# Start addresses of the matmul operands in an attention and two-MoE kernel, moved to multiples of 512 bytes

## The chip, the cores and the metric

The kernel runs on one core of a Trainium2 chip (trn2). The metric is the time of the whole program on the device, in microseconds. The kernel before takes 1743.55 us, the median of three runs (1741.39 to 1744.86). All arithmetic is float32. Matmuls of the two expert stages take float32r operands, which hold fewer bits, so the kernel splits each float32 operand into a rounded part ("hi") and the rest ("lo") and adds three products.

## The reference

Inputs are q, k and v of shape (2, 8, 768, 64), and the weights of two mixtures of experts over 1536 tokens of width 512.

```python
scores = scale * np.matmul(q, k.transpose(0, 1, 3, 2)) + bias      # ALiBi slopes by distance
scores = np.where(is_global | is_local, scores, -1e9)              # 8 global keys, 96 local ones
a = softmax(scores);  x = np.matmul(a, v)                          # -> (1536, 512)
# first mixture, 8 experts, hidden width 1024
P = np.exp(x @ w_gate - max)
for _ in range(8):
    P /= P.sum(1, keepdims=True) + 1e-9
    P /= P.sum(0, keepdims=True) + 1e-9
    P *= N / E
for e in range(8): out += P[:, e:e+1] * (np.maximum(x @ w1[e], 0.0) @ w2[e])
# second mixture, 4 experts, on the first one's output, with given weights
p = domain_probs / (domain_probs.sum(-1, keepdims=True) + 1e-9)
for e in range(4): out += p[:, e:e+1] * (np.maximum(x @ w1[e], 0.0) @ w2[e])
```

## The kernel before

Attention runs first, in units of two heads by 128 queries; after the first ten units its steps are slotted between the matmuls of the first expert. Then come eleven more experts (twelve in all, `expert_tensor` from line 894), the same program for each. An expert works through three blocks of 512 tokens (the first expert's first block is taken as two of 256). In a block there are two kinds of work on TensorE:

- the hidden layer, for 8 slices f of the hidden width and 4 slices k of the model width, into `h_ps`. `products` (line 861) issues three matmuls for each (f, k), lines 864 to 866. The moving operand is 512 tokens of `x_hi` or `x_lo`, the stationary one is 128 columns of `w1_hi` or `w1_lo`. That is 96 matmuls in a block. ScalarE then writes relu(h) rounded to `h_hi` (line 945) and VectorE the rest to `h_lo` (line 969);
- the output layer, for 4 groups of 128 tokens and 8 slices f, into `y_ps`, by the same three lines. The moving operand is 512 columns of `w2_hi` or `w2_lo`, the stationary one is 128 tokens of `h_hi` or `h_lo`. That is 96 matmuls as well. VectorE adds the result to `acc` (line 999).

Each matmul has its own load of the stationary operand (LDWEIGHTS, 128 float32 in each partition, 512 bytes); TensorE loads the next one while the present matmul streams. Meanwhile weights come by DMA into `stage`, ScalarE rounds them (line 846) and GpSimd computes the rest (line 859).

SBUF buffers are laid out in the order in which `sb(...)` is called, one behind the other, each rounded up to 32 bytes per partition. In front of them lie the scratch of the DMA descriptors (16384 bytes per partition by default) and four small constants (128 bytes). So the first buffer, `x_hi` (line 77), begins at byte 16512 of the partition, which is 128 more than a multiple of 512. `x_lo`, `w1_hi`, `w1_lo`, `w2_hi`, `w2_lo`, the split queries and keys (`q_parts`, `k_hi`, `k_lo`) and `stage` follow, all whole multiples of 512 bytes long, so all of them begin at 128 over a multiple of 512, and so does every 128-column slice of theirs that a matmul takes. Behind `stage` come `ident` and `ones` and then small tiles (`wg`, `wg_parts`, `gate`, `mix` and others, lines 94 to 108), whose odd lengths add up. The buffers after them, `h_hi` and `h_lo` (line 168), `v_sb`, `p_sb`, `pt_sb` and `table` begin at 352 over a multiple of 512; `acc`, `q_sb` and `k_sb` at 416.

| operand | where | bytes over a multiple of 512, before | after |
|---|---|---|---|
| `x_hi`, `x_lo` | hidden layer and logits, moving | 128 | 0 |
| `w1_hi`, `w1_lo` | hidden layer, stationary | 128 | 0 |
| `w2_hi`, `w2_lo` | output layer, moving | 128 | 0 |
| `h_hi`, `h_lo` | output layer, stationary | 352 | 0 |
| `k_hi`, `k_lo`, `q_parts` | split scores, moving and stationary | 128 | 0 |
| `v_sb`, `p_sb`, `pt_sb` | attention, float32 | 352 | 0 |
| `wg_parts` (slice k) | logits, stationary | 256 + 64 k | 128 + 64 k |
| `q_sb`, `k_sb`, `acc` | attention, transposes, float32 | 416 | 288 |

Of the kernel before, what the change touches and what calls it, by code (L numbers as in the profile page):

```python
# [8 lines left out]
F32R = mybir.dt.float32r  # L9
# [3 lines left out]
P = 128  # L13
BLOCK = 512
GLOBALS = 16
WINDOW = 256
FIRST = GLOBALS + P
# [7 lines left out]
def fused_attention_moe(nc, q_tiles, k_windows, v_windows, q_twice, k_twice, keys, values, n_global, n_local, w_gate,  # L25
# [11 lines left out]
    HEADS, D, FF = 2 * PAIRS, w1a.shape[1], w1a.shape[2]  # L37
# [3 lines left out]
    KC, FC = D // P, FF // P  # L41
    NB, NT = TOKENS // BLOCK, BLOCK // P
    TT = TOKENS // P
    HALF = PAIRS // 2
# [21 lines left out]
    with ExitStack() as ctx:  # L66
        def sb(name, shape, dt=F32):
            return ctx.enter_context(nc.sbuf_tensor(name, shape, dt))
# [5 lines left out]
            return ctx.enter_context(nc.semaphore(name))  # L74


        x_hi = sb("x_hi", [P, KC, TOKENS], F32R)
        x_lo = sb("x_lo", [P, KC, TOKENS], F32R)
        w1_hi = sb("w1_hi", [P, KC, FF], F32R)
# [3 lines left out]
        with ExitStack() as between:  # L83
# [3 lines left out]
                            for name, n in (("k_raw", WINDOW), ("q_raw", P)))  # L87
            k_hi, k_lo, q_parts = ([between.enter_context(nc.sbuf_tensor(f"{name}{i}", [P, 2, n], F32R))
                                    for i in range(2)]
                                   for name, n in (("k_hi", WINDOW), ("k_lo", WINDOW), ("q_parts", P)))  # L90
        stage = sb("stage", [P, KC, FF])
        ident = sb("ident", [P, P])
        ones = sb("ones", [P, P])
        wg = sb("wg", [P, KC, E1])
# [11 lines left out]
        limits = sb("limits", [P, 4])  # L106
        tests = sb("tests", [1, 8])
        windowed = sb("windowed", [1, 1], I32)

        s_ps = [psum(f"s_ps{i}", [P, 512]) for i in range(2)]
        pt_ps = psum("pt_ps", [P, 2, 2, P])
# [51 lines left out]
        x2_hi_done = sem("x2_hi_done")  # L165
        x2_done = sem("x2_done")

        h_hi = sb("h_hi", [P, FC, BLOCK], F32R)
        h_lo = sb("h_lo", [P, FC, BLOCK], F32R)


        v_sb = [sb(f"v_sb{i}", [P, 2, HALF * P]) for i in range(2)]
        p_sb = [sb(f"p_sb{i}", [P, 2, WINDOW]) for i in range(2)]
        pt_sb = [sb(f"pt_sb{i}", [P, 2, 2, P]) for i in range(2)]
        table = sb("table", [P, HEADS, 2 * FIRST])
        neg_max = sb("neg_max", [P, 2, 2])
        sums = sb("sums", [P, 2, 2])

# [1186 lines left out]
```

## Time and profile before

| | |
|---|---|
| median of three runs | 1743.55 us (1741.39 to 1744.86) |
| span of the profiled execution, first to last instruction | 1739.1 us |
| TensorE busy with matmuls | 1716.3 us, 99% of the span |
| TensorE weight loads | 1392.3 us, 80% (they overlap the matmuls) |
| VectorE, ScalarE, GpSimd busy | 27%, 21%, 16% |
| matmul records of the hidden layer, output layer | 3552, 3456 |

The profile gives the span of the profiled execution but not its time on the device; the median of the runs is 4.4 us over the span, and this is taken for what lies around it. A matmul's duration in the profile (some 390 ns) overlaps with that of the next one, so the rate of the matmuls is read from the distance between their starts, not from their durations.

### The profile page before, as it was taken

Reading aid. Unit: us, or ns where it says so; the run is one execution under the profiler, and the core shown is the slowest. Engines: PE = TensorE matmul, PEld = TensorE weight load, DVE = VectorE, ACT = ScalarE, POOL = GpSimd, SP = SyncE. Lnnn points to the kernel's source line nnn. Section 1 sums busy time; section 2 is a strip of 40 time slices with the busy share of each in tenths; the row PEclk is TensorE's granted clock in tenths of the full one; section 3 lists DMA queues with packets and bytes.
Section 4 is the critical chain, followed back from the end, with each engine's and each line's share of the span. In section 5 each row is a group of like instructions: output and inputs, shape, how many; then the busy total and the mean of one; then the engine's idle time right before and its main releaser. Section 6 shows DMA issues by size and latency. Waiting matters only on the chain.

```text
span 1739.1 us, 19844 instructions
## 1 busy us (share of the span) xinstructions
PE 1716.3 (99%) x7895; PEld 1392.3 (80%) x7895; DVE 475.2 (27%) x996; ACT 362.6 (21%) x691; POOL 282.4 (16%) x167
## 2 busy tenths in 40 slices
PE   7999989999999999999999999999999999999999
PEld 5887767888888888888888888888888888888887
DVE  7777453222111111111111111222111111111111
ACT  4655311111111111112112112112112102112110
POOL 3334122012013003004004004003003102102100
PEclk8999999999999999999999999999999999999999
DMA  5433211002002003003003003002002101101000
GB/s 168 133 119 118 83 49 50 1 14 83 0 5 91 0 0 96 0 0 96 0 0 96 0 0 97 1 1 73 25 0 60 38 1 49 48 0 48 24 24 24
DMA packets 42740, 74.68 MB, mean 43 GB/s; under 512 B 5824, under 2 KB 18112, under 8 KB 42688
## 3 DMA queue, kind: packets, MB, share of 16 engines
q1 hardware_dynamic: 41600, 71.88, 13.0%
q10 hardware_dynamic: 1088, 2.10, 0.4%
q8 instruction: 33, 0.54, 0.1%
q14 instruction: 19, 0.16, 0.0%
HBM read 70.82 MB, written 3.15 MB: 43 GB/s over the span
## 4 chain that ended last, share of the span: by engine, by line
PE 97%; DVE 1%; issue 0%; DMA 0%; SPq 0%; ACT 0%; DVEq 0%
PE y_ps L864 15%; PE y_ps L865 15%; PE y_ps L866 15%; PE h_ps L864 15%; PE h_ps L866 15%; PE h_ps L865 15%; PE x_ps L600 2%; PE pt_ps L583 1%; PE s_ps L569 1%; PE s_ps L266 1%; PE s_ps L1043 0%; DMA q_sb<-q_tiles 0%; DVE acc L495 0%; DVE sums L489 0%; DVE p_sb L480 0%
## 5 line engine op out<-in xcount | busy, mean ns | idle before, releaser
L864 PE MATMUL h_ps<-x_hi,w_hi 128*128 128x512 f32 (+1 forms) x1184 | 458.1, 387 | 3.3 <-issue 3.3
L864 PE MATMUL y_ps<-w_hi,h_hi 128*128 128x512 f32 x1152 | 457.9, 397 | 0.0
L865 PE MATMUL y_ps<-w_lo,h_hi 128*128 128x512 f32 x1152 | 456.0, 396 | 0.0
L866 PE MATMUL y_ps<-w_hi,h_lo 128*128 128x512 f32 x1152 | 455.6, 395 | 0.0
L866 PE MATMUL h_ps<-x_hi,w_lo 128*128 128x512 f32 (+1 forms) x1184 | 454.5, 384 | 0.0
L865 PE MATMUL h_ps<-x_lo,w_hi 128*128 128x512 f32 (+1 forms) x1184 | 454.1, 384 | 0.0
L945 ACT ACTIVATE h_hi<-h_ps 128x512 fp32r<-128x512 f32 (+1 forms) x296 | 173.4, 586 | 1255.4 <-PE h_ps L866 1255.4
L859 POOL TENSOR_TENSOR w_lo<-stage,w_hi 128x1024 fp32r<-128x1024 f32 x96 | 229.2, 2404 | 1249.0 <-ACT w_hi L846 1248.8
L969 DVE SCALAR_TENSOR_TENSOR h_lo<-h_ps,h_hi 128x512 fp32r<-128x512 f32 (+1 forms) x296 | 200.3, 677 | 573.9 <-ACT h_hi L945 573.6
L864 PEld LDWEIGHTS h_ps<-x_hi,w_hi 128*128 128x128 f32 x1184 | 222.7, 188 | 46.6 <-issue 3.4
L866 PEld LDWEIGHTS y_ps<-w_hi,h_lo 128*128 128x128 f32 x1152 | 216.5, 188 | 53.0
L865 PEld LDWEIGHTS y_ps<-w_lo,h_hi 128*128 128x128 f32 x1152 | 216.6, 188 | 52.0
L864 PEld LDWEIGHTS y_ps<-w_hi,h_hi 128*128 128x128 f32 x1152 | 216.6, 188 | 51.9
L866 PEld LDWEIGHTS h_ps<-x_hi,w_lo 128*128 128x128 f32 x1184 | 222.6, 188 | 43.9
L865 PEld LDWEIGHTS h_ps<-x_lo,w_hi 128*128 128x128 f32 x1184 | 222.8, 188 | 42.9
L999 DVE SCALAR_TENSOR_TENSOR acc<-y_ps,gate,acc 128x512 f32<-128x512 f32 x84 | 63.1, 751 | 342.2 <-PE y_ps L866 341.7
L846 ACT ACTIVATE w_hi<-stage 128x1024 fp32r<-128x1024 f32 x94 | 95.5, 1052 | 0.0
L999 DVE SCALAR_TENSOR_TENSOR acc<-y_ps,mix,acc 128x512 f32<-128x512 f32 x36 | 27.0, 750 | 171.2 <-PE y_ps L866 171.2
L523 ACT ACTIVATE p_sb<-p_sb,neg_max 128x256 f32<-128x256 f32 (+1 forms) x88 | 42.6, 486 | 12.5 <-DVE neg_max L480 12.1
L600 PE MATMUL x_ps<-pt_sb,v_sb 128*64 128x128 f32 (+1 forms) x384 | 40.0, 291 | 0.0
L600 PEld LDWEIGHTS x_ps<-pt_sb,v_sb 128*64 128x64 f32 (+1 forms) x384 | 23.6, 137 | 17.0 <-issue 14.9
L536 ACT ACTIVATE pt_sb<-pt_ps 128x512 f32<-128x512 f32 x40 | 23.9, 598 | 51.2 <-PE pt_ps L583 51.2
(112 smaller groups left out, 496.3 us busy)
## 6 DMA issues: line engine op xcount, KB each, us to landing
stage<-moe_w SPq DMA_DIRECT2D x92, 512.0 KB, 3.9
v_sb<-v_windows SPq DMA_DIRECT2D x24, 256.0 KB, 3.3
k_raw<-k_twice SPq DMA_DIRECT2D x24, 256.0 KB, 2.7
k_sb<-k_windows SPq DMA_DIRECT2D x12, 256.0 KB, 2.8
q_raw<-q_twice SPq DMA_DIRECT2D x24, 128.0 KB, 3.0
result<-acc SPq DMA_DIRECT2D x12, 256.0 KB, 2.0
stage<-moe_w ACTq DMA_DIRECT2D x4, 512.0 KB, 4.8
q_sb<-q_tiles SPq DMA_DIRECT2D x24, 64.0 KB, 3.4
```

The costliest lines, as they stand in the source:

```text
L266: mm = pe.matmul(s_ps[u % 2][:, par * WINDOW:(par + 1) * WINDOW], q_parts[i % 2][:, par, :], k[i % 2][:, par, :], start=(k is k_hi), stop= ...
L523: act.activation(p, p, ACT.Exp, bias=neg_max[:, u % 2, par:par + 1], scale=-1.0, accum_out=sums[:, u % 2, par:par + 1]).then_inc(exp_done, 1)
L536: act.activation(pt[:, :, :, :], pt_ps[:, :, :, :], ACT.Copy).then_inc(turn_copied, 1)
L600: mm = pe.matmul(x_ps[par * HD:(par + 1) * HD, hp, :], v_sb[s % 2][0:n, c, h * HD:(h + 1) * HD], pt_sb[u % 2][0:n, c, par, :], start=(c == ...
L846: act.activation(hi, raw, ACT.Copy).then_inc(w_hi_done, 1)
L859: pool.tensor_tensor(lo, raw, hi.bitcast(F32), ALU.subtract).then_inc(w_done, 1)
L864: pe.matmul(dst, w_hi, m_hi, start=first, stop=False)
L865: pe.matmul(dst, w_hi, m_lo, start=False, stop=False)
L866: return pe.matmul(dst, w_lo, m_hi, start=False, stop=last)
L945: act.activation(h_hi[:, f, cols], h_ps[f % 2][:, 0:tokens], ACT.Relu).then_inc(h_hi_done, 1)
L969: dve.scalar_tensor_tensor(h_lo[:, f, cols], h_ps[f % 2][:, 0:tokens], 0.0, h_hi[:, f, cols].bitcast(F32), ALU.max, ALU.subtract).then_inc ...
L999: dve.scalar_tensor_tensor(acc_tile(m), y, weight, acc_tile(m), ALU.mult, ALU.add).then_inc(y_done, 1)
```

## The change

It moves buffers and changes nothing else: each engine carries out the same instructions in the same order. The scratch in front is set to 4096 bytes, a pad of 384 bytes (`consts_to_512`) follows the constants, and `h_hi`, `h_lo`, `v_sb`, `p_sb`, `pt_sb` and `table` are allocated ahead of the small tiles and no longer behind them. `x_hi` now begins at 4608, which is 9 times 512; the table above has what follows for the others.

```diff
+        sb("consts_to_512", [P, 96])
         x_hi = sb("x_hi", [P, KC, TOKENS], F32R)
...
         stage = sb("stage", [P, KC, FF])
+        h_hi = sb("h_hi", [P, FC, BLOCK], F32R)
+        h_lo = sb("h_lo", [P, FC, BLOCK], F32R)
+
+
+        v_sb = [sb(f"v_sb{i}", [P, 2, HALF * P]) for i in range(2)]
+        p_sb = [sb(f"p_sb{i}", [P, 2, WINDOW]) for i in range(2)]
+        pt_sb = [sb(f"pt_sb{i}", [P, 2, 2, P]) for i in range(2)]
+        table = sb("table", [P, HEADS, 2 * FIRST])
         ident = sb("ident", [P, P])
...
-        h_hi = sb("h_hi", [P, FC, BLOCK], F32R)
-        h_lo = sb("h_lo", [P, FC, BLOCK], F32R)
-
-
-        v_sb = [sb(f"v_sb{i}", [P, 2, HALF * P]) for i in range(2)]
-        p_sb = [sb(f"p_sb{i}", [P, 2, WINDOW]) for i in range(2)]
-        pt_sb = [sb(f"pt_sb{i}", [P, 2, 2, P]) for i in range(2)]
-        table = sb("table", [P, HEADS, 2 * FIRST])
...
-    nc = bacc.Bacc("TRN2", target_bir_lowering=False, num_devices=1)
+    nc = bacc.Bacc("TRN2", target_bir_lowering=False, num_devices=1, dynamic_dma_scratch_size=4096)
```

## Rows read from the trace of the kernel before

**Rows 1.** The page's chain of work that ended last, share of the span.
```profile
PE 97%; DVE 1%; issue 0%; DMA 0%; SPq 0%; ACT 0%; DVEq 0%
```
**Rows 2.** Stretches: us, busy us (instructions) by engine, granted clock, DMA share, GB/s.
```profile
250.00:1110.00 860.00, 856.72 (x3721) 698.44 (x3721) 178.75 (x283) 140.19 (x204) 124.46 (x52) 1.00 0.10 32
1140.00:1700.00 560.00, 560.00 (x2452) 456.74 (x2451) 111.93 (x158) 93.11 (x139) 76.40 (x32) 1.00 0.09 30
```
**Rows 3.** PE, order of time: start us, us, line; a hidden run's start, y's start.
```profile
1470.33 0.39 PE L866 MATMUL y_ps<-w_hi,h_lo 128*128 128x512 f32 x1
1470.56 0.39 PE L864 MATMUL h_ps<-x_hi,w_hi 128*128 128x512 f32 x1
1470.78 0.39 PE L865 MATMUL h_ps<-x_lo,w_hi 128*128 128x512 f32 x1
...
1492.09 0.40 PE L866 MATMUL h_ps<-x_hi,w_lo 128*128 128x512 f32 x1
1492.33 0.39 PE L864 MATMUL y_ps<-w_hi,h_hi 128*128 128x512 f32 x1
```
**Rows 4.** PE, order of time: the end of that y run and the next hidden run's start.
```profile
1514.49 0.39 PE L866 MATMUL y_ps<-w_hi,h_lo 128*128 128x512 f32 x1
1514.72 0.39 PE L864 MATMUL h_ps<-x_hi,w_hi 128*128 128x512 f32 x1
```
**Rows 5.** PE, order of time: the ends of that hidden run and of the output run behind it.
```profile
1536.25 0.40 PE L866 MATMUL h_ps<-x_hi,w_lo 128*128 128x512 f32 x1
1536.48 0.40 PE L864 MATMUL y_ps<-w_hi,h_hi 128*128 128x512 f32 x1
...
1558.65 0.39 PE L866 MATMUL y_ps<-w_hi,h_lo 128*128 128x512 f32 x1
1558.88 0.39 PE L864 MATMUL h_ps<-x_hi,w_hi 128*128 128x512 f32 x1
```
**Rows 6.** Groups by line and form: count, busy us, mean ns, idle before them.
```profile
L864 PE MATMUL y_ps<-w_hi,h_hi 128*128 128x512 f32 x1152 | 457.9, 397 | 0.0
L864 PE MATMUL h_ps<-x_hi,w_hi 128*128 128x512 f32 x1120 | 438.4, 391 | 3.3 <-issue 3.3
L864 PE MATMUL h_ps<-x_hi,w_hi 128*128 128x256 f32 x64 | 19.6, 307 | 0.0
L864 PEld LDWEIGHTS h_ps<-x_hi,w_hi 128*128 128x128 f32 x1184 | 222.7, 188 | 46.6 <-issue 3.4
L864 PEld LDWEIGHTS y_ps<-w_hi,h_hi 128*128 128x128 f32 x1152 | 216.6, 188 | 51.9
```
**Rows 7.** PE, order of time: the logits, whose stationary operand is `wg_parts`.
```profile
204.18 0.40 PE L1043 MATMUL s_ps<-x_lo,wg_parts 128*128 128x512 f32 x1
204.41 0.40 PE L1043 MATMUL s_ps<-x_hi,wg_parts 128*128 128x512 f32 x1
...
205.58 0.39 PE L1043 MATMUL s_ps<-x_lo,wg_parts 128*128 128x512 f32 x1
205.81 0.39 PE L864 MATMUL y_ps<-w_hi,h_hi 128*128 128x512 f32 x1
```
**Rows 8.** PE, order of time: split scores of 256 columns.
```profile
138.03 0.28 PE L266 MATMUL s_ps<-k_lo,q_parts 128*128 128x256 f32 x1
138.15 0.28 PE L266 MATMUL s_ps<-k_hi,q_parts 128*128 128x256 f32 x1
138.27 0.28 PE L266 MATMUL s_ps<-k_lo,q_parts 128*128 128x256 f32 x1
138.39 0.60 PE L583 MATMUL pt_ps<-ident,p_sb 128*128 128x128 f32 x4
```
**Rows 9.** Groups by line on ScalarE, VectorE and GpSimd that feed or drain TensorE.
```profile
L945 ACT ACTIVATE h_hi<-h_ps 128x512 fp32r<-128x512 f32 (+1 forms) x296 | 173.4, 586 | 1255.4 <-PE h_ps L866 1255.4
L859 POOL TENSOR_TENSOR w_lo<-stage,w_hi 128x1024 fp32r<-128x1024 f32 x96 | 229.2, 2404 | 1249.0 <-ACT w_hi L846 1248.8
L969 DVE SCALAR_TENSOR_TENSOR h_lo<-h_ps,h_hi 128x512 fp32r<-128x512 f32 (+1 forms) x296 | 200.3, 677 | 573.9 <-ACT h_hi L945 573.6
L999 DVE SCALAR_TENSOR_TENSOR acc<-y_ps,gate,acc 128x512 f32<-128x512 f32 x84 | 63.1, 751 | 342.2 <-PE y_ps L866 341.7
```

## The prediction, made before the changed kernel ran

> **What bounds the kernel now.** I read the chain of work that ended last first: 97% of the span is TensorE [rows 1]. The stretches say the same from another side: in 1420 of the span's 1739 us TensorE is busy for all but 3 us, at a granted clock of 1.00, which is the higher level, 2.4 GHz [rows 2]. The other engines wait for it: ScalarE 1255 us for the hidden layer's matmuls, GpSimd 1249 us [rows 9]. So the time is the number of matmuls times the distance between their starts, and only that distance can bring or cost anything much. It is not the duration in the groups by line (391 and 397 ns), since matmuls overlap [rows 6].
>
> The distance is read from the order of time. A hidden run of 96 matmuls begins at 1470.56 and the output run behind it at 1492.33: 21.77 us, 226.8 ns for each [rows 3]. The output run begins at 1492.33, and the next hidden run at 1514.72: 22.39 us, 233.2 ns [rows 3, 4]. The next pair of runs gives 21.76 and 22.40 us [rows 4, 5]; over both pairs it is 226.7 and 233.3 ns. At 2.4 GHz 512 columns are 213.3 ns, so each hidden matmul has 13.4 ns over its columns and each output matmul 20.0 ns. Both have the same shape, the same type, the same three source lines, and neither waits for another engine.
>
> What differs? Not the moving operand: `x` and `w2` both begin at 128 over a multiple of 512. The stationary one does: `w1` at 128, `h` at 352. Three rows point to it.
> - The distance changes with the load that runs under a matmul, not with that matmul. From the last hidden matmul to the first output matmul, under which `h_hi` is loaded, it is 1492.33 - 1492.09, 240 ns as the view rounds; from the last output matmul to the first hidden one, under which `w1_hi` is loaded, it is 230 ns [rows 3, 4]. Rounded to 10 ns these two are weak each, but both go that way.
> - The logits have the same moving `x` as the hidden layer, and a stationary operand at 256 to 448 over a multiple of 512. From 204.18 to 205.81 there are seven distances, 232.9 ns each: the output layer's figure, with the hidden layer's moving operand [rows 7].
> - Split scores of 256 columns, moving and stationary both at 128, are 120 ns apart (138.03 to 138.39, three distances) [rows 8]. 256 columns are 106.7 ns; the rest is 13.3 ns, as in the hidden layer. So the excess belongs to a load and not to a column, and a pair at equal offsets has 13.3 ns again.
>
> So in this trace a stationary operand at the same offset within 512 bytes as the moving one costs about 13.4 ns a matmul, and one at a different offset (by 128, 192, 224, 256 or 320 bytes) about 20. The load is 188 ns long in both kinds [rows 6]; the cost is in how it and the stream get along.
>
> **The change part by part.** The instructions and their order stay; only addresses move.
> - *Output layer.* Moving and stationary go to offset 0, both the same, as is now so in the hidden layer. Each distance falls from 233.3 to the hidden run's 226.7 ns, by 6.6 ns (the view's rounding of 0.01 us leaves 0.1 to 0.2 ns of it open). There are three lines of 1152 records [rows 6], 3456: 22.8 us. All of it lies on the path, for nothing else ends late there.
> - *Hidden layer.* Both operands go from 128 to 0. If only the distance between the two offsets counts, nothing changes: 3552 loads (three lines of 1120 and of 64) [rows 6] by 0 ns. The trace has no pair at 0, so this is bounded from both sides: upwards by the worst offset seen, 6.6 ns a load or +23.4 us; downwards by the columns alone, 13.4 ns or -48 us. I take 0, since three sets of operands at unlike absolute offsets cost the same 20 ns, and the two with equal offsets the same 13.4.
> - *Logits.* `wg_parts` moves to 128 to 320, moving `x` to 0: still unequal. 24 matmuls by at most 6.6 ns either way: 0.2 us; zero taken.
> - *Split scores.* Equal before and after: 96 matmuls at most 6.6 ns slower or 13.3 ns faster each, -1.3 to +0.6 us; zero taken.
> - *float32 matmuls of attention, and transposes.* `v_sb`, `p_sb`, `pt_sb` go from 352 to 0, `q_sb`, `k_sb` and `acc` from 416 to 288. They are about 770 of 7895 records, and most run while the first 200 us wait in turn for VectorE, ScalarE and TensorE. Nearest row: 6.6 ns a load, for some 800 of them, -5 to +5 us at the very ends; zero taken.
> - *ScalarE, VectorE, GpSimd, DMA.* Their operands move as well. A hidden group of 12 matmuls takes 2.7 us, and ScalarE's 0.59 and VectorE's 0.68 us behind it are hidden under the next group [rows 9]; VectorE's 0.75 us stands against 24 output matmuls, 5.4 us after the change. GpSimd's eight pieces are 19 us of an expert's 132. Even 10% on any of these would stay covered. The smaller scratch holds descriptors that this kernel's queues (SyncE's and ScalarE's) would have to want; the DMA share is 0.10 [rows 2], and a late stage load has tens of us of room.
>
> The sum: 1739.1 - 22.8 = 1716.3 us of span, and with the 4.4 us around it 1720.7. Against the median of 1743.55 it is 1720.7 as well, 1.3% less. What is late next is TensorE again.
>
> **A rule that speaks against this.** The operands' offsets should not matter at all by the Trainium skill: "TensorE: Matmul & The Clock Gate", Step-by-step, holds that the engine has two independent SBUF read ports, and that loading the next weights does not take bandwidth from the running matmul; "SBUF — State Buffer", Who interferes with whom, says that PE never waits on anyone. By it the sum would be 0. The rows disagree so far: a distance that follows the operand being loaded, 232.9 against 226.7 ns with one and the same moving operand [rows 3, 4, 7]. The first of these pages (Back-to-back issue gap) also gives 512 columns 2.5 ns over the columns, 215.8 ns; at that rate for all 7008 loads, as an estimate, the kernel would be about 100 us shorter.
>
> **The rivals.**
> - *Offset 0 is better than equality alone.* A load of 512 bytes that begins at a multiple of 512 touches one such piece, and any other two; if this is part of the 13.4 ns, the hidden layer gains as well. At the most the whole excess goes in both: 3456 x 20.0 + 3552 x 13.4 = 117 us, 1627; half of the hidden layer's excess from both is 7008 x 6.7 = 47 us more than forecast, 1674. For it: the trace has no load at 0, and the excess of 13.4 has no other cause that I can name. Against it: `w1` at 128 and the split scores at 128 both have it, whereas a split into two pieces is just as true of the operands at 20, so the number of pieces explains nothing seen so far. Chance 0.14.
> - *Only part of the gain,* say because the pattern of three products (`w_hi` is streamed twice, for `h_hi` and `h_lo`) falls into another rhythm than the hidden layer's: between 1725 and 1741. Chance 0.06.
> - *It is not the offset* (or the rule above holds): the 6.6 ns belong to something else in `h_hi`, such as its being written by ScalarE a few us before. The logits speak against it, since `wg_parts` is written once by VectorE and is slow too. Time 1743.5. That the change doesn't do what it says is near to this: `wg_parts`, `acc`, `q_sb` and `k_sb` stay off a multiple of 512, but the four buffers that carry 7008 loads are all on one. Chance 0.10.
> - *Slower.* The offset of the stationary operand alone decides, and 128 is the good one: of the offsets seen, 128 has 13.4 ns, and 256 to 448 have 20; 0 is the neighbour of 448 in a row of 512. Then the output layer stays at 233.3 ns and the hidden layer rises to it: +3552 x 6.6 = 23.4 us, 1767. It decides as soon as the absolute offset counts for more than the difference of the two. Against it: it needs the 128 bytes of the constants to have hit the good place by luck, while equality needs no luck, since both operands got the same shift. Chance 0.10.
>
> **How the numbers follow.** Forecast 0.60, 1716 to 1725 by the rounding of the distances and the attention's small terms. A range that holds 8 in 10 has to take in the partial gain (0.06), no change (0.10) and the nearest third of the deeper gain (0.05): 1705 to 1748. It leaves out most of the deeper gain and the slower case. Some 0.2%, 3.5 us, is about what a measurement of this kernel can tell from no change. Faster: 0.60 + 0.14 + 0.06 = 0.80; same 0.10; slower 0.10.
>
> **What would show it.** In the trace of the changed kernel an output run of 96 matmuls should take 21.8 us and no longer 22.4, and a hidden run 21.8 as before; the mean duration of the `y_ps` groups should fall from 397 to the 389 to 391 of `h_ps`; TensorE still at a granted clock of 1.00, with over 99% of the later span busy. Logits should still be some 233 ns apart. A hidden run of 22.4 us would mean the slower rival, one clearly under 21.7 the deeper one, and an output run still at 22.4 that the offset is not the cause. The forecast is wrong in its base if the hidden run moves at all.

## The result and the profile after

| | before | after |
|---|---|---|
| median | 1744.20 us (1741.39 to 1744.97, 4 runs) | 1719.83 us (1719.45 to 1720.66, 4 runs) |
| span of the profiled execution | 1739.1 us | 1717.7 us |
| ratio | | 0.9866, 95% interval 0.9854 to 0.9877 |

The kernel is 1.3% faster. The forecast was 1720.7 us. The 33 further runs of the kernel before, beside the experiments below, have medians of 1742.86 to 1743.59 us.

The order of time on TensorE answers to [rows 3, 4]: the start of a hidden run, the start of the output run behind it, and the start of the next hidden run (start us, duration us).

```profile
1452.98 0.39 PE L863 MATMUL h_ps<-x_hi,w_hi 128*128 128x512 f32 x1
...
1474.51 0.39 PE L865 MATMUL h_ps<-x_hi,w_lo 128*128 128x512 f32 x1
1474.74 0.39 PE L863 MATMUL y_ps<-w_hi,h_hi 128*128 128x512 f32 x1
...
1496.27 0.39 PE L865 MATMUL y_ps<-w_hi,h_lo 128*128 128x512 f32 x1
1496.50 0.39 PE L863 MATMUL h_ps<-x_hi,w_hi 128*128 128x512 f32 x1
```

The hidden run takes 21.76 us, as before, and the output run 21.76 in place of 22.39. The same holds throughout: from 300 us on, all 31 output runs of the trace of before take 22.39 us and all 31 of the changed kernel 21.76. Both kinds now stand at 226.7 ns a matmul. The page's groups by line answer to [rows 6]; here the hidden groups hold both of their forms, and the line numbers are one less:

```profile
L863 PE MATMUL h_ps<-x_hi,w_hi 128*128 128x512 f32 (+1 forms) x1184 | 457.7, 387 | 3.7 <-issue 2.9
L863 PE MATMUL y_ps<-w_hi,h_hi 128*128 128x512 f32 x1152 | 451.1, 392 | 0.0
L863 PEld LDWEIGHTS h_ps<-x_hi,w_hi 128*128 128x128 f32 x1184 | 222.5, 188 | 47.1 <-issue 3.1
L863 PEld LDWEIGHTS y_ps<-w_hi,h_hi 128*128 128x128 f32 x1152 | 216.9, 188 | 44.4
```

The output group's mean went from 397 to 392 ns, where the prediction named 389 to 391; on the two other lines of `products` it is 390. The hidden group, both forms together, has 387 ns before and after. The loads are 188 ns long as before, so a load's own duration tells nothing of all this. The stretches answer to [rows 2]:

```profile
250.00:1110.00 860.00, 857.10 (x3783) 709.51 (x3782) 183.62 (x290) 143.46 (x210) 124.14 (x52) 1.00 0.10 32
1140.00:1700.00 560.00, 560.00 (x2487) 463.87 (x2487) 114.73 (x163) 96.42 (x144) 76.22 (x32) 1.00 0.09 30
```

TensorE is as busy as before and its clock the same; in the same 1420 us it gets through 6270 matmuls and no longer 6173. A busy share of 99% was true of both kernels and hid the whole gain. The logits, whose pairs of offsets have the same differences as before, stay at their distance: seven of them between 204.46 and 206.09, 232.9 ns each, the figure of [rows 7].

```profile
204.46 0.40 PE L1042 MATMUL s_ps<-x_lo,wg_parts 128*128 128x512 f32 x1
...
206.09 0.40 PE L863 MATMUL y_ps<-w_hi,h_hi 128*128 128x512 f32 x1
```

### The profile page after: what moved, and what is told of

Its sections match the earlier page's. It is cut to its first block, busy times and chain, and to the rows that moved or that the text cites. A ratio compares the mean times of both kernels' runs of the same rounds, so it can differ in the third digit from the quotient of the medians.

```text
span 1717.7 us, 19844 instructions
## 1 busy us (share of the span) xinstructions
PE 1695.2 (99%) x7895; PEld 1393.8 (81%) x7895; DVE 474.2 (28%) x996; ACT 362.8 (21%) x691; POOL 281.9 (16%) x167
## 4 chain that ended last, share of the span: by engine, by line
PE 97%; DVE 2%; issue 0%; ACT 0%; DMA 0%; SPq 0%; DVEq 0%; ACTq 0%
PE h_ps L863 15%; PE y_ps L863 15%; PE h_ps L864 15%; PE h_ps L865 15%; PE y_ps L864 15%; PE y_ps L865 15%; PE x_ps L599 2%; PE pt_ps L582 1%; PE s_ps L568 1%; PE s_ps L265 1%; PE s_ps L1042 0%; DVE p_sb L479 0%; DMA q_sb<-q_tiles 0%; DVE sums L488 0%; PE s_ps L1177 0%
## 5 line engine op out<-in xcount | busy, mean ns | idle before, releaser
L863 PE MATMUL y_ps<-w_hi,h_hi 128*128 128x512 f32 x1152 | 451.1, 392 | 0.0
L865 PE MATMUL y_ps<-w_hi,h_lo 128*128 128x512 f32 x1152 | 449.3, 390 | 0.0
L864 PE MATMUL y_ps<-w_lo,h_hi 128*128 128x512 f32 x1152 | 449.2, 390 | 0.0
L944 ACT ACTIVATE h_hi<-h_ps 128x512 fp32r<-128x512 f32 (+1 forms) x296 | 173.3, 586 | 1234.4 <-PE h_ps L865 1234.3
```

The costliest lines, as they stand in the source:

```text
L863: pe.matmul(dst, w_hi, m_hi, start=first, stop=False)
L864: pe.matmul(dst, w_hi, m_lo, start=False, stop=False)
L865: return pe.matmul(dst, w_lo, m_hi, start=False, stop=last)
L944: act.activation(h_hi[:, f, cols], h_ps[f % 2][:, 0:tokens], ACT.Relu).then_inc(h_hi_done, 1)
```

## The experiments

**1. Offsets alone.** A kernel of nothing but matmuls, each source line with a pair of offsets of its own, first the moving operand's, then the stationary one's, in bytes (the comments give the kernel's line):

```diff
+            for _ in range(REPEATS): mm = pe.matmul(*at(0, 0), start=True, stop=True)      # line 60
+            for _ in range(REPEATS): mm = pe.matmul(*at(0, 32), start=True, stop=True)     # line 61
...
+            for _ in range(REPEATS): mm = pe.matmul(*at(0, 224), start=True, stop=True)    # line 67
+            for _ in range(REPEATS): mm = pe.matmul(*at(0, 256), start=True, stop=True)    # line 68
...
+            for _ in range(REPEATS): mm = pe.matmul(*at(224, 224), start=True, stop=True)  # line 76
...
+            for _ in range(REPEATS): mm = pe.matmul(*at(224, 128), start=True, stop=True)  # line 89
```

> This kernel leaves out the whole computation but for copies: it measures the disputed cost by itself. 61 source lines hold 36 matmuls each (float32r, 512 columns, 128-column loads, no other engine at work), every line with its own offset of the moving and of the stationary operand, in bytes over a multiple of 512. Read the last 24 distances of each line. Theory 1 (the difference of the two offsets, taken within 512 bytes, decides): 226.7 ns where it is 0, at moving offset 0 and at 224 alike, and 233.3 where it is 128, 192, 224, 256 or 320; the second sweep (moving at 224) repeats the first one as a function of the difference. Theory 2 (the stationary operand's own offset decides, 0 and 128 good, 256 to 448 bad): the line with moving at 224 and stationary at 128 (difference 416) has 226.7, that with both at 224 to 480 has 233.3, and moving the moving operand alone changes nothing. Theory 3 (the excess belongs to the load): with 256 and 128 columns the excess over the columns stays 13.3 and 20 ns. Differences that no kernel has had so far (32, 64, 96, 352 to 480, and 4 to 16 bytes) are open: a place under 226.7 would show that something is left to gain.

Its order of time on TensorE, the first matmul of some lines (36 matmuls lie between a line's start and the next one's):

```profile
34.74 0.39 PE L61 MATMUL ps<-move,still 128*128 128x512 f32 x1
43.13 0.40 PE L62 MATMUL ps<-move,still 128*128 128x512 f32 x1
...
84.95 0.40 PE L67 MATMUL ps<-move,still 128*128 128x512 f32 x1
93.35 0.39 PE L68 MATMUL ps<-move,still 128*128 128x512 f32 x1
101.52 0.39 PE L69 MATMUL ps<-move,still 128*128 128x512 f32 x1
...
160.14 0.39 PE L76 MATMUL ps<-move,still 128*128 128x512 f32 x1
168.33 0.39 PE L77 MATMUL ps<-move,still 128*128 128x512 f32 x1
...
268.69 0.40 PE L89 MATMUL ps<-move,still 128*128 128x512 f32 x1
277.09 0.39 PE L90 MATMUL ps<-move,still 128*128 128x512 f32 x1
```

A line has 36 matmuls. Line 61 (difference 32) takes 8.39 us and line 67 (224) 8.40, which is 233 ns a matmul. Line 68 (difference 256) takes 8.17 us, 227 ns. Line 76, with both operands at 224, takes 8.19; line 89 (moving at 224, stationary at 128) takes 8.40. The distances of all lines, as the mean of the last 24 of each in the trace, by the stationary operand's offset less the moving one's:

| difference in bytes | 0 | 32 | 64 | 96 | 128 | 160 | 192 | 224 |
|---|---|---|---|---|---|---|---|---|
| moving at 0, ns | 226.7 | 233.3 | 233.3 | 234.2 | 232.6 | 233.3 | 228.9 | 233.3 |
| the same, 256 further | 226.7 | 233.3 | 233.3 | 234.3 | 232.6 | 233.3 | 228.9 | 233.3 |
| moving at 224, ns | 226.7 | 233.3 | 233.3 | 234.2 | 232.7 | 233.3 | 228.9 | 233.3 |
| the same, 256 further | 226.7 | 233.3 | 233.3 | 234.2 | 232.6 | 233.3 | 228.9 | 233.3 |

Three things follow for matmuls of 512 columns. The difference decides and neither offset by itself: the rows agree to 0.1 ns. The pattern repeats after 256 bytes and not after 512, which the prediction had wrong. And no other engine is at work here, so none has a part in it. Moving the moving operand (to 32, 64, 128, 256, 352 and 480) and leaving the other at 0 gave the same values by the difference, to 0.1 ns. With a stationary operand of 64 columns in place of 128 the distance was 230.0 ns at difference 0 and 230.8 at 224, so the 6.6 ns are a figure for loads of 128 columns. The operands of the kernel before, 224 apart, had 233.3 ns in this kernel, as they had there.

**2. All operands at 352.** The changed kernel with all its buffers 352 bytes further: every operand of the two expert layers is off a multiple of 512 by the same amount.

```diff
-        sb("consts_to_512", [P, 96])
+        sb("consts_to_512", [P, 96 + 88])
```

> The changed kernel with the pad in front 352 bytes longer: moving and stationary operands all begin at 352 over a multiple of 512, none at a multiple. Theory 1 (equality of the offsets): 1720 us, as the changed kernel, both layers at 226.7 ns. Theory 2 (the stationary operand's own offset): both layers at 233.3 ns, 1720 + 7008 x 6.6 = 1766 us. Theory of multiples of 512, or of 64: slower than 1740 as well.

Measured: 1720.76 us (1716.77 to 1724.84), ratio to the kernel before 0.9879 (0.9862 to 0.9895). The start of a hidden run, of the output run and of the next hidden one:

```profile
1450.23 0.39 PE L863 MATMUL h_ps<-x_hi,w_hi 128*128 128x512 f32 x1
...
1471.99 0.39 PE L863 MATMUL y_ps<-w_hi,h_hi 128*128 128x512 f32 x1
...
1493.75 0.39 PE L863 MATMUL h_ps<-x_hi,w_hi 128*128 128x512 f32 x1
```

Both runs take 21.76 us. A multiple of 512 is not what matters, and 352, the offset of `h_hi` before, is not bad by itself. The rival by which the stationary operand's own offset decides would have had 1766 us.

**3. `h_hi` and `h_lo` at 128 in the changed kernel.** The offset that `w1` had in the kernel before.

```diff
+        sb("h_shift", [P, 32])
         h_hi = sb("h_hi", [P, FC, BLOCK], F32R)
         h_lo = sb("h_lo", [P, FC, BLOCK], F32R)
+        sb("h_shift_back", [P, 96])
```

> The changed kernel with h_hi and h_lo alone moved to 128 over a multiple of 512 (the offset at which w1 was good before), w2 at 0. Theory 1 (equality): the output layer back at 233.3 ns, 1720 + 22.8 = 1743 us, hidden layer 226.7. Theory 2 (128 is a good offset of the stationary operand by itself): 1720 us.

Measured: 1743.14 us (1741.05 to 1744.81), ratio 1.0001 (0.9991 to 1.0011). The whole gain is gone with two buffers moved by 128 bytes.

```profile
1471.47 0.40 PE L865 MATMUL h_ps<-x_hi,w_hi 128*128 128x512 f32 x1
...
1493.27 0.40 PE L865 MATMUL y_ps<-w_hi,h_hi 128*128 128x512 f32 x1
...
1515.58 0.40 PE L865 MATMUL h_ps<-x_hi,w_hi 128*128 128x512 f32 x1
```

The output run takes 22.31 us (232.4 ns), the hidden run 21.80.

**4. One part of the change alone, on the kernel before.** `h_hi` and `h_lo` go from 352 to 128, where `x`, `w1` and `w2` already were. The buffers behind them (`v_sb`, `p_sb`, `pt_sb`, `table`, `acc`, `q_sb`, `k_sb`) move by the same 288 bytes. The scratch gives 512 bytes of room.

```diff
+        sb("h_shift", [P, 72])
         h_hi = sb("h_hi", [P, FC, BLOCK], F32R)
...
+    nc = bacc.Bacc("TRN2", target_bir_lowering=False, num_devices=1, dynamic_dma_scratch_size=15872)
```

> The kernel before with one part of the change alone: a pad of 288 bytes ahead of h_hi (and 512 bytes less scratch, to make room, which leaves every other offset), so that h_hi and h_lo begin at 128 over a multiple of 512 as w2, x and w1 do. No matmul operand stands at a multiple of 512. Theory 1: 1720 us, the whole gain of the change. Theory of multiples of 512: 1743 us.

Measured: 1723.11 us (1721.20 to 1724.22), ratio 0.9884 (0.9867 to 0.9900). That is 19.9 us under the runs of before on the same chip, and the interval overlaps with that of the whole change (0.9854 to 0.9877). The start of a hidden run, of the output run and of the next hidden one:

```profile
1456.14 0.39 PE L865 MATMUL h_ps<-x_hi,w_hi 128*128 128x512 f32 x1
...
1477.90 0.39 PE L865 MATMUL y_ps<-w_hi,h_hi 128*128 128x512 f32 x1
...
1499.66 0.39 PE L865 MATMUL h_ps<-x_hi,w_hi 128*128 128x512 f32 x1
```

Both runs are 21.76 us, and there is nothing left in them for the other parts to bring. The profiled execution has 3.2 us more in its span than that of the changed kernel; where they come from is told in the last section.

**5. The smaller scratch alone,** on the kernel before.

```diff
+    nc = bacc.Bacc("TRN2", target_bir_lowering=False, num_devices=1, dynamic_dma_scratch_size=4096)
```

> The kernel before with the smaller scratch alone (4096 bytes for 16384): each buffer moves down by 12288 bytes, a multiple of 512, so all offsets are as before. Theory 1: 1743 us, no change. Theory that room in front or the scratch itself matters: something else.

Measured: 1743.38 us (1740.69 to 1745.93), ratio 0.9999 (0.9989 to 1.0008). It brings nothing but room.

**6. `h_hi` and `h_lo` at 256,** and **7. at 192,** in the changed kernel, by pads as in experiment 3 (64 and 48 elements ahead of `h_hi`). The two are to tell a period of 256 bytes from one of 512, and a cost that has sizes in between from a mere yes or no.

> The changed kernel with h_hi and h_lo at 256 over a multiple of 512 and w2 at 0. Theory 1 as the prediction had it (difference within 512 bytes): 1743 us. Theory 1 as the sweep of offsets has it (difference within 256 bytes): 1720 us.

> The changed kernel with h_hi and h_lo at 192 over a multiple of 512. By the sweep (228.9 ns at a difference of 192) the output layer costs 2.2 ns a load over the changed kernel: 3456 x 2.2 = 7.6 us, 1727.5 us. A theory that knows only equal and unequal: 1743 us.

Measured: 1721.96 us at 256 (1720.27 to 1724.92; ratio 0.9883, 0.9866 to 0.9900), and 1729.35 us at 192 (1727.90 to 1730.95; 0.9921, 0.9904 to 0.9937). The forecasts by the offsets of experiment 1 were 1720 and 1727.5; by the prediction's own reading it would have been 1743 for both. The output run of each, from its start to the next hidden run's, is 21.76 us at 256 and 21.98 us at 192 (229.0 ns):

```profile
1477.28 0.39 PE L865 MATMUL y_ps<-w_hi,h_hi 128*128 128x512 f32 x1
...
1499.04 0.39 PE L865 MATMUL h_ps<-x_hi,w_hi 128*128 128x512 f32 x1
```

```profile
1484.87 0.39 PE L865 MATMUL y_ps<-w_hi,h_hi 128*128 128x512 f32 x1
...
1506.85 0.39 PE L865 MATMUL h_ps<-x_hi,w_hi 128*128 128x512 f32 x1
```

**8. Both stationary operands at 64.** `w1_hi`, `w1_lo`, `h_hi` and `h_lo`, with `x` and `w2` at 0: a kernel worse than the one before.

```diff
+        sb("w1_shift", [P, 16])
         w1_hi = sb("w1_hi", [P, KC, FF], F32R)
         w1_lo = sb("w1_lo", [P, KC, FF], F32R)
+        sb("w1_shift_back", [P, 112])
...
+        sb("h_shift", [P, 16])
         h_hi = sb("h_hi", [P, FC, BLOCK], F32R)
         h_lo = sb("h_lo", [P, FC, BLOCK], F32R)
+        sb("h_shift_back", [P, 112])
```

> The changed kernel with the stationary operands of both layers (w1_hi, w1_lo, h_hi, h_lo) at 64, moving ones at 0. By theory 1 both layers take 233.3 ns: 1720 + 7008 x 6.67 = 1766.5 us, 1.3% slower than the kernel before, whose hidden layer was at the good difference. Theory that the hidden layer's 226.7 ns have another cause than its offsets: 1743 us.

Measured: 1763.89 us (1762.51 to 1764.80), ratio 1.0120 (1.0103 to 1.0136). The output run and the hidden run behind it:

```profile
1467.87 0.39 PE L867 MATMUL y_ps<-w_hi,h_hi 128*128 128x512 f32 x1
...
1490.27 0.39 PE L867 MATMUL h_ps<-x_hi,w_hi 128*128 128x512 f32 x1
...
1512.67 0.39 PE L867 MATMUL y_ps<-w_hi,h_hi 128*128 128x512 f32 x1
```

22.40 us both. So the hidden layer of the kernel before was fast because of where its buffers lay. Of 44 us over the changed kernel, half is the hidden layer's. The forecast was 1766.5, 2.6 us more.

**9. Is there a better place?** Matmuls alone again, the stationary operand moved in steps of 4 bytes; then moving operands in pieces with gaps, and stationary ones with a step.

```diff
+            for _ in range(REPEATS): mm = pe.matmul(*at(0, 4, (1, 0), 1), start=True, stop=True)
...
+            for _ in range(REPEATS): mm = pe.matmul(*at(0, 252, (1, 0), 1), start=True, stop=True)
...
+            for _ in range(REPEATS): mm = pe.matmul(*at(0, 0, (4, 64), 1), start=True, stop=True)
...
+            for _ in range(REPEATS): mm = pe.matmul(*at(0, 0, (1, 0), 4), start=True, stop=True)
```

> Again matmuls alone, the computation left out: 36 of 512 columns on each source line. First the stationary operand's offset in steps of 4 bytes from 0 to 252, the moving one at 0. The first such kernel had 226.67 ns at differences of 0, 256 and 508 bytes, 228.9 at 192 and 448, and 232.5 to 234.3 at the other multiples of 32, so theory 1 now says: the difference within 256 bytes decides. Open: whether any of the 64 places is under 226.67, which would beat the changed kernel. Theory of a collision that is only shifted: none is, 226.67 is the floor. Then moving operands in 2, 4 and 8 pieces with gaps, and stationary ones with a step of 2, 4, 5 and 7 elements, all beginning at 0: if the two streams get in each other's way by their place within 256 bytes, gaps and steps change the distance; if only the start counts, all stay at 226.67.

The first matmuls of lines 95 and 96 (offsets 120 and 124) and of lines 106 and 107 (164 and 168), 36 matmuls in a line:

```profile
276.89 0.39 PE L95 MATMUL ps<-move,still 128*128 128x512 f32 x1
285.06 0.39 PE L96 MATMUL ps<-move,still 128*128 128x512 f32 x1
...
368.29 0.39 PE L106 MATMUL ps<-move,still 128*128 128x512 f32 x1
376.83 0.39 PE L107 MATMUL ps<-move,still 128*128 128x512 f32 x1
```

Line 95 takes 8.17 us, 227 ns a matmul, and line 106 8.54 us, 237 ns. None of the 64 places is under 226.7 ns. Seven have it: 0, 120, 132, 144, 156, 204 and 252 (means of the last 24 distances, to 0.1 ns). The most common value is 233.3, and the worst is 237.7, at 164. Moving operands in pieces had 226.6 to 240.0 ns, the worst with four pieces and gaps of 64 bytes; stationary ones with a step of 2, 4, 5 and 7 elements had 233.3, 235.0, 236.6 and 238.8. The load itself takes 193 ns with a step of 2, near the 188 of before, but 300 to 312 ns with the longer steps, which may be a reason of its own for their distances. The pieces and the step of 2 are enough to say that it is not the start alone that counts. No offset beats the changed kernel; whether a mixture of other patterns would was not tried.

**10. Other types and fewer columns.**

```diff
+            for _ in range(REPEATS): mm = pe.matmul(*bf(0, 96, 512), start=True, stop=True)    # line 78, bfloat16
...
+            for _ in range(REPEATS): mm = pe.matmul(*full(0, 0, 256), start=True, stop=True)   # line 86, float32
```

> Matmuls alone, the computation left out, 36 on each source line. bfloat16 operands, 512 columns, stationary offset 0 to 224 in steps of 32: theory that loads and streams of 4 bytes an element get in each other's way: no dependence on the offset, and a distance of some 216 ns (the 2.5 ns over the columns that the Trainium skill gives); theory that any load does so: 226.7 against 233.3 again. Plain float32 of 256 columns: the trace of the kernel before has single matmuls of that form some 215 ns apart, so no dependence is expected. float32r of 256 and 384 columns over the eight offsets: the first such kernel had 120.0, 118.7 and 117.8 ns at 0, 128 and 224 for 256 columns, and 173.3 and 176.7 at 0 and 224 for 384; if the good difference is 0 only for runs of 384 and 512 columns, the 256-column sweep has its lowest place elsewhere. Then 512 columns at a difference of 128 behind five other offsets: the two kernels so far had 232.6 and 233.3 there; if the rhythm depends on where it is entered, the value will change with what went ahead, while 0 gives 226.7 from everywhere.

The first matmul of lines 78 and 79 (bfloat16, 36 in a line), and of lines 86 and 87 (float32, 72 records in a line, since the profile has two for a matmul):

```profile
50.64 0.38 PE L78 MATMUL ps<-move_b,still_b 128*128 128x512 bf16 x1
58.41 0.38 PE L79 MATMUL ps<-move_b,still_b 128*128 128x512 bf16 x1
...
101.28 0.38 PE L86 MATMUL ps<-raw 128*128 128x256 f32 x1
116.82 0.38 PE L87 MATMUL ps<-raw 128*128 128x256 f32 x1
```

bfloat16: 7.77 us for 36, 215.8 ns, at all eight offsets (a few records are missing there; the doubled distances across them are left out). float32 of 256 columns: 15.54 us for 72 records, 215.8 ns each, at 0, 64 and 224 alike. The kernel's own float32r matmuls are 10.9 ns over that at the best. The Trainium skill, "TensorE: Matmul & The Clock Gate", Back-to-back issue gap, has 2.5 ns over the columns for a matmul by itself; the bfloat16 stream here, a load with each matmul, has the 215.8 ns that this gives for 512 columns. bfloat16 differs from float32r in one more thing: its load takes 98 ns and not 188. float32r by columns:

| difference in bytes | 0 | 32 | 64 | 96 | 128 | 160 | 192 | 224 |
|---|---|---|---|---|---|---|---|---|
| 256 columns, ns | 120.0 | 118.3 | 117.8 | 117.4 | 118.7 | 120.0 | 117.8 | 117.8 |
| 384 columns, ns | 173.3 | 173.3 | 174.7 | 176.7 | 176.0 | 176.7 | 173.3 | 176.7 |

At 256 columns difference 0 is among the worst; at 384 it is among the best. In experiment 1 128 columns took 111.7 ns at differences 0, 128 and 224 alike. At 512 columns, difference 128 had the same repeating series of seven distances in all its five places of this kernel (241, 232, 231, 232, 228, 230 and 232 ns, to 1 ns; the last 24 average to 232.1 to 232.7 by where the series is cut). In experiment 9 it alternated between some 238 and 229, mean 233.3: there the rhythm is not a matter of the difference alone. Difference 0, with loads of 128 columns, had 226.7 on every line but the first of each kernel, which begins at the low clock (427 ns a matmul).

## Why the prediction was right, and where it was not

**The bound and its measure: right.** The time was the number of matmuls times the distance of their starts, and the gain is seen nowhere but there.

**The 4.4 us around the span: too much, and made good by luck.** In all runs on record that have both figures, a run takes only 1.7 to 1.9 us more than its span. The rest of the 4.4 us was the profiled execution of the kernel before being a quicker one than its median. On the other side the span came to 1717.7 us and not to 1716.3; 1.1 of these 1.4 us were lost in the attention, by about the 200th matmul, which starts at 49.66 and not at 48.57 us. The one term was 2.3 us too long and the other 1.4 too short; they cancel in part, so the forecast's distance of 0.9 us from the median says less than the distances of the matmuls do.

**The output layer's term: right.** 3456 loads by 6.6 ns was 22.8 us. The medians differ by 24.4 us, the spans of the two profiled executions by 21.4. An output run went from 22.39 to 21.76 us, which is 6.6 ns a matmul. Experiments 3 and 4 show that `h_hi` and `h_lo` carry it: moved alone they take it away, and moved with the buffers behind them they bring nearly all of it.

**The hidden layer's term, zero: right.** It stayed at 226.7 ns although the trace of before had no pair at offset 0. This was the uncertain term, from +23 to -48 us, and the choice was made by the reading that the difference decides. Experiments 1 and 2 bear that reading out, and experiment 8 shows the upper bound of 6.6 ns as well, 22.40 us a hidden run, in a layout that has it.

**The period of 512 bytes: wrong.** The prediction took offsets "within 512 bytes" and counted 256 among the bad differences. Differences of 256 are as good as 0 (226.7 ns in experiment 1, 1721.96 us in experiment 6). It had this from the logits, where one of four slices stood 256 away; the seven distances of such a row are an average over four slices. In experiment 9 the line at offset 132 had six distances of 231 to 239 ns before it settled at 226.7; with two matmuls for each slice the logits may never have settled, which no run shows by itself. No step of the sum used a difference of 256, so the time was right all the same.

**"About 20 ns at any different offset": too coarse.** A difference of 192 has 15.6 ns over the columns, and seven of 64 places in steps of 4 bytes have the good 13.4. Equality is one good choice, not the only one. Experiment 7 priced this in the kernel to 2 us.

**"The excess belongs to a load and not to a column": wrong, and with it one of the three rows that the reading rested on.** The split scores of 256 columns [rows 8] had 13.3 ns over their columns, and the prediction took that for the mark of a pair at equal offsets. With 256 columns all differences have 10.7 to 13.3 ns, and equal offsets are at the upper end. So that row was no evidence. The logits as a whole were. The change of the distance with the operand being loaded, weak as it was on two distances, holds over the trace of before: from 300 us on, the 32 steps from a hidden run to an output run average 234.7 ns and the 32 back 226.4. It is no rule for single matmuls, though: with `h` at 128 in experiment 3 they are 232.5 and 233.3. For the split scores and the first expert's two blocks of 256 tokens the cost of the choice is at most 2.6 ns for 288 matmuls, 0.7 us.

**The rivals.** The slower one (the stationary operand's own offset decides) falls by experiments 2 and 3. "It is not the offset" falls by experiment 3, where nothing but the place of `h_hi` and `h_lo` brings the 22 us back. "Only part of the gain" falls by the output run, which came all the way to 21.76 us. The deeper gain falls by experiment 9: at 512 columns 226.7 ns is the lowest of all offsets tried. By the rule that the offsets do not matter, nothing would have changed. The runs agree with it for bfloat16 at eight offsets and for plain float32 at three, and not for float32r, where 512 columns take 226.7 to 237.7 ns by nothing but a place in SBUF.

**What stays open** is the mechanism. Of the types tried, only float32r has the effect; plain float32 takes twice as long per column and bfloat16 has a load half as long, and which of these spares them was not tried. For float32r of 512 columns the runs show that it depends on the difference within 256 bytes and on how the moving operand is cut into pieces, and that it settles into a rhythm. What in TensorE or the memory makes it so, no run here shows.

## What to carry to other kernels

Where float32r matmuls of 512 columns bound a kernel, look at the distance of their starts over a long run, layer by layer, and not at the busy share; if two layers of the same shape differ by a few ns, compare the addresses of their operands. Let moving and stationary operands begin at the same place within 256 bytes: one pad behind a row of small tiles (and 512 bytes less scratch to make room) brought 1.2%, and moving two buffers by 128 bytes took it away. For bfloat16 of 512 columns and plain float32 of 256 it was no matter at the offsets tried, and for float32r of 256 columns other differences are as good or better by up to 2.6 ns.

## What was not expected of the hardware

**A time that depends on an address, by as much as 11 ns in 226.** By offset alone the distance of float32r matmuls of 512 columns was 226.7 to 237.7 ns, and with pieces and steps up to 240.0, with no other engine at work.

**A low clock at the end of the first expert, once or twice.** TensorE waits 5.5 us for VectorE's work on `gate` ahead of a matmul that adds up columns (to some 248 us). The granted clock falls in this gap, to 0.55 and 0.52 in the first stretch below, near the lower level (1.2 GHz), and is back at the higher one in the second. At 272 us the experts' loop begins, behind 3 us of idle time, and there executions part. The stretches from 247 to 254, 254 to 271 and 271 to 279 us, first in experiment 4's kernel, then in the changed one (the columns as in [rows 2]):

```profile
247.00:254.00 7.00, 5.20 (x13) 4.23 (x14) 4.24 (x10) 0.00 (x0) 1.63 (x1) 0.55 0.46 161
254.00:271.00 17.00, 15.63 (x72) 12.61 (x70) 9.86 (x39) 0.00 (x0) 0.00 (x0) 0.98 0.00 1
271.00:279.00 8.00, 6.31 (x16) 4.98 (x17) 0.29 (x2) 0.79 (x2) 0.00 (x0) 0.57 0.02 4
```

```profile
247.00:254.00 7.00, 5.53 (x14) 4.46 (x15) 3.91 (x10) 0.00 (x0) 1.30 (x1) 0.52 0.47 153
254.00:271.00 17.00, 15.27 (x71) 12.36 (x70) 10.00 (x39) 0.00 (x0) 0.00 (x0) 1.00 0.00 1
271.00:279.00 8.00, 6.83 (x30) 5.68 (x31) 1.12 (x2) 2.61 (x4) 2.16 (x1) 1.00 0.02 4
```

In the first kernel the last stretch has a clock of 0.57 and 16 matmuls, in the second 1.00 and 30. The hidden run that begins there takes 24.57 us (272.69 to 297.26) in the first and 21.89 (272.17 to 294.06) in the second. These 2.7 us, with 0.5 us by which the first is late already, are the difference of the two spans (1720.9 and 1717.7 us). Of the nine profiled executions of whole kernels, those of experiments 3 to 7 have this second stretch at a low clock, and those of the kernel before, the changed kernel and experiments 2 and 8 have not. This does not go by the speed of the layout, as experiment 5 has the offsets of the kernel before; whether it goes by the layout at all, one profile of each cannot tell. The runs of one kernel spread by 1.2 us (the changed kernel) to 8.1 us (experiment 2), so a gain under 3 us would have to be looked for in the distances and not in the total.
